# All attention units in one stage ahead of the matrix products, and split weights made through a ring to DRAM

### What does this kernel compute?

```python
# q, k, v: (4, 8, 768, 64); mem_k, mem_v: (4, 8, 8, 64); float32
for c in range(24):                       # chunks of 32 queries
    keys = mem_k + k[l_start:r_end]       # 8 memory keys, 16 left, 32, 8 right
    scores = scale * q_c @ k_full.T
    scores = scores - max(scores)
    a = exp(scores) / (sum(exp(scores)) + 1e-09)
    out[c] = a @ v_full
x = out as (3072, 512)
h = x @ w1_in;  g = h - tanh(h);  x = g @ w1_out            # 512 -> 2048 -> 512
h = x @ w2_in;  g = max(h, 0) + alpha * min(h, 0);  out = g @ w2_out
```

### What was edited?

All 48 attention units run first, in one pipelined stage: TensorE does scores(n), turn(n-3) and mix(n-4) in one step. ScalarE takes both PSUM results, GpSimd normalizes, and the row sums come from a `reduce_sum` of VectorE where they came from `accum_out` of the exponentials. The attention output of the later blocks goes to DRAM and is loaded per block. The split weights are made as pieces of 128x256 in a ring of four (`pw`), stored to DRAM, and every operand buffer is filled from there: 22 pieces in the attention stage, 66 in block 0, and the 88 of the second layer in blocks 1 and 2. The products use four banks.

```diff
+NI = NM + 4
+PW = 4
+def pieces_at(bk, p, i):
+    if bk == 0:
+        if p >= NP - 2:
+            return range(0)
+        at = [(NM * x) // NI for x in range(NI)]
+        return [NI * (p + 2) + x for x in range(NI) if at[x] == i]
+    if bk >= NB:
+        return range(0)
+    gap = (bk - 1) * NP * NM + NM * p + i
+    gaps = (NB - 1) * NP * NM
+    return [NI * NP + t for t in range(NI * NP) if t * gaps // (NI * NP) == gap]
...
-        m_ps = [bank(f"m_ps{p}") for p in range(2)]
...
+        m_ps = ps[0:4]
+        y_ps = ps[4:8]
+        far_ps = [ps[2], ps[3], ps[4], ps[5]]
+        s_ps = ps[0:3]
+        t_ps = ps[3:5]
+        x_ps = ps[5:7]
...
+            def keep_piece(e):
+                k, x = divmod(e, NI)
+                sp.wait_ge(pw_lo_ready, e + 1)
+                src = pw[:, e % PW, :, :].bitcast(F32)
...
+                sp.dma_start(dst, src).then_inc(pw_out[e % PW], 16)
...
             for bk in range(BLOCKS):
                 for p in range(NP):
                     for i in range(NM):
+                        for e in due:
+                            keep_piece(e)
+                        due = pieces_at(bk, p, i)
...
                         fill_wi(NM * pr + i + WIR)
...
+            for n in range(NU + 4):
+                if n < NU:
+                    scores(n)
+                elif n < NU + 3:
+                    product(0, n - NU)
+                if 3 <= n < NU + 3:
+                    turn(n - 3)
+                if n >= 4:
+                    mix(n - 4)
...
+            def high_piece(e):
+                k, x = divmod(e, NI)
...
+                if e >= PW:
+                    wait_piece_out(act, e - PW)
+                act.copy(pw[:, e % PW, 0, :], w_piece(e)).then_inc(pw_hi_ready, 1)
...
+            for n in range(NU + 4):
+                if 3 <= n < NU + 3:
+                    take_probT(n - 3)
+                if n >= 4:
+                    take_x(n - 4)
+                if 19 <= n < 19 + 4 * NM and (n - 19) % 2 == 0:
+                    m = (n - 19) // 2
+                    high_x(0, m // 2, m % 2)
+                if 2 <= n < 2 + 2 * NI:
+                    high_piece(n - 2)
+                if n < NU:
+                    exps(n)
...
             def inverse_sum(n):
                 dve.wait_ge(exp_ready, n + 1)
+                dve.reduce_sum(rows[:, n % 4, :], prob[:, n % P0, :, :], AX.X).then_inc(row_ready, 1)
+                dve.wait_ge(row_ready, n + 1)
...
+            def low_piece(e):
+                if e % NI == 0:
+                    sum_w(e // NI)
+                dve.wait_ge(pw_hi_ready, e + 1)
+                dve.tensor_tensor(pw[:, e % PW, 1, :], w_piece(e), pw[:, e % PW, 0, :].bitcast(F32),
+                                  ALU.subtract).then_inc(pw_lo_ready, 1)
...
+            for n in range(NU + 1):
+                if n < NU:
+                    mask_max(n)
+                if n >= 1:
+                    inverse_sum(n - 1)
+                if 2 <= n < 2 + 2 * NI:
+                    low_piece(n - 2)
+                if 20 <= n < 28:
+                    sum_x(0, (n - 20) // 2, (n - 20) % 2)
+                if 21 <= n < 21 + 4 * NM and (n - 21) % 4 == 0:
+                    low_x(0, (n - 21) // 4, 1)
```

More of the change, by code:

```diff
@@ L37 @@
 UB = TB // QB
+NU = NJ
 NM = 7
@@ L148, in build @@
         gs = sb("gs", P, [128, GR, 2, T], F32R)
+        A = P
+        prob = sb("prob", A, [128, P0, PAIRS, KEYS])
+        A += 4 * P0 * PAIRS * KEYS
+        probT = sb("probT", A, [KEYS, 2, PAIRS, 128])
+        A += 4 * 2 * PAIRS * 128
+        mask = sb("mask", A, [128, 3, KEYS])
+        A += 4 * 3 * KEYS
+        ident = sb("ident", A, [128, 128])
+        A += 4 * 128
+        nmax = sb("nmax", A, [128, 4, PAIRS])
+        rows = sb("rows", A + 64, [128, 4, PAIRS])
+        pden = sb("pden", A + 128, [128, 4, PAIRS])
+        prcp = sb("prcp", A + 192, [128, 4, PAIRS])
+        assert A + 256 <= P + 4 * GR * 2 * T
         P += 4 * GR * 2 * T
@@ L182, in build @@
         P += 4 * 2 * DM
-        def bank(name):
-            return ctx.enter_context(nc.psum_tensor(name, [128, 512], F32))
-        m_ps = [bank(f"m_ps{p}") for p in range(2)]
[L188 to L195, removed]
+        pw = sb("pw", P, [128, PW, 2, 256], F32R)
+        P += 4 * PW * 512
+        ps = [ctx.enter_context(nc.psum_tensor(f"bank{b}", [128, 512], F32)) for b in range(8)]
+        m_ps = ps[0:4]
[4 more added lines that the diff above has]
+        x_ps = ps[5:7]
         def sem(name):
@@ L203, in build @@
         mask_ready = sem("mask_ready")
[L204 to L207, removed]
+        qk_in = [sem(f"qk_in{s}") for s in range(QK0)]
+        v_in = [sem(f"v_in{s}") for s in range(V0)]
         alpha_in = sem("alpha_in")
-        wi_raw_in = sem("wi_raw_in")
+        wi_raw_in = [sem(f"wi_raw_in{s}") for s in range(2)]
         wo_raw_in = [sem(f"wo_raw_in{s}") for s in range(2)]
         wi_in = [sem(f"wi_in{s}") for s in range(WIR)]
-        wi_out = [sem(f"wi_out{s}") for s in range(WIR)]
         wo_in = [sem(f"wo_in{s}") for s in range(WOR)]
-        wo_out = [sem(f"wo_out{s}") for s in range(WOR)]
+        pw_out = [sem(f"pw_out{s}") for s in range(PW)]
+        xs_out = [sem(f"xs_out{s}") for s in range(2)]
         x_in = sem("x_in")
@@ L264, in wait_gate, with wait_piece_out, half @@
                 eng.wait_ge(g2_ready, 4 * (pr - NB * NP) + j + 1)
-        def piece(c):
+        def wait_piece_out(eng, e):
+            eng.wait_ge(pw_out[e % PW], 16 * (e // PW + 1))
+        def half(c):
             return slice(256 * c, 256 * c + 256)
@@ L274, in x_operand, with w_piece @@
             if i in T_OF:
-                return xt[:, T_OF[i], :, piece(c)]
+                return xt[:, T_OF[i], :, half(c)]
             return {0: x_half(0, 0, c), 4: x_half(1, 0, c), 6: x_half(1, 1, c)}[i]
-        def w_operand(i):
-            return wi_raw[:, A_OF[i], :] if i in A_OF else w_sum[:, S_OF[i], :]
+        def w_piece(e):
+            k, x = divmod(e, NI)
+            if x < NM:
+                return wi_raw[:, k % 2, A_OF[x], :] if x in A_OF else w_sum[:, S_OF[x], :]
+            return wo_raw[:, (x - NM) // 2, half((x - NM) % 2)]
         block = ctx.enter_context(nc.Block())
@@ new lines, in load_wo_raw @@
+            def load_wo_raw(k):
+                if k >= 1:
+                    sp.wait_ge(pw_lo_ready, NI * k)
+                for e in range(2):
+                    src = (w1_out if k < NP else w2_out)[2 * (k % NP) + 1 - e, :, :]
+                    sp.dma_start(wo_raw[:, e, :], src).then_inc(wo_raw_in[e], 16)
+            def keep_piece(e):
+                k, x = divmod(e, NI)
+                sp.wait_ge(pw_lo_ready, e + 1)
+                src = pw[:, e % PW, :, :].bitcast(F32)
+                if x < NM:
+                    dst = wi_scratch[NM * k + x, :, :, :]
+                else:
+                    dst = wo_scratch[2 * k + 1 - (x - NM) // 2, :, :, half((x - NM) % 2)]
+                sp.dma_start(dst, src).then_inc(pw_out[e % PW], 16)
+                if x == NM - 1 and k + 2 < 2 * NP:
+                    load_wi_raw(k + 2)
+                if x == NI - 1 and k + 1 < 2 * NP:
+                    load_wo_raw(k + 1)
@@ L341, in fill_wo, with store_x, load_x @@
             def fill_wo(n):
-                if n not in wo_fill:
-                    return
                 blk, r = divmod(n, 2 * FT)
                 f = tile_of(r)
[L346 to L351, removed]
+                if n >= WOR:
+                    sp.wait_ge(g_used, n - WOR + 1)
+                if blk % NB == 0 and r < FT:
+                    k = NP * (blk // NB) + f // 2
+                    for c in range(2):
+                        wait_piece_out(sp, NI * k + NM + 2 * (1 - f % 2) + c)
                 sp.dma_start(wo[:, n % WOR, :, :].bitcast(F32), wo_scratch[(blk // NB) * FT + f, :, :, :])\
                     .then_inc(wo_in[n % WOR], 16)
+            def store_x(g):
+                sp.wait_ge(x_ready, XG * g + XG)
+                sp.dma_start(x_scratch[:, :, bass.ds(XG * QB * g, XG * QB)], xs[:, g % 2, :, :])\
+                    .then_inc(xs_out[g % 2], 16)
+            def load_x(bk):
+                sp.wait_ge(x_lo_ready, x_lo_count(bk - 1))
+                if bk == 1:
+                    sp.wait_ge(x_lo0_ready, NM)
+                if bk < NB:
+                    for s in range(2):
+                        sp.wait_ge(xs_out[s], 16 * (NU - UB) // XG // 2)
+                    src = x_scratch[:, :, bass.ds(TB * bk, TB)]
+                else:
+                    for s in range(2):
+                        sp.wait_ge(y_out[s], 16 * 4 * (bk - NB + 1))
+                    src = y_scratch[:, :, bass.ds(TB * (bk - NB), TB)]
+                sp.dma_start(x_raw[:, :, :], src).then_inc(x_in, 16)
             def store_y(bk, ph, d):
@@ L362, in store_y @@
                 sp.dma_start(dst, stages[s][:, :]).then_inc(y_out[s], 16)
[L364 to L372, removed]
```

(239 more changed lines are left out.)

405 lines of the change are left out of this document (91 added, 314 removed).

### What did one profiled run look like?

How to read it: one execution, slowest core, us unless ns; L and a number is a source line. 1 busy time by engine, 2 the same in 40 slices (tenths; PEclk the granted TensorE clock), 3 DMA queues, 4 the chain that set the end, 5 groups by cost and what they waited for, 6 DMA issues and landing times.

```text
span 1164.1 us, 17309 instructions
## 1 busy us (share of the span) xinstructions
PE 1115.9 (96%) x6048; PEld 900.2 (77%) x6048; DVE 686.2 (59%) x1139; ACT 408.8 (35%) x1037; POOL 364.0 (31%) x333
## 2 busy tenths in 40 slices
PE   6769999999999999999999999999999999999998
PEld 5646777787777778888888777778788888788887
DVE  6775767573444457233364778786466684566651
ACT  5546566542444445222243333234111132111121
POOL 2437575600534340255532455420011100111100
PEclk9769999999999999999999999999999999999999
DMA  9526877675766656675646876576665565665554
GB/s 262 182 96 235 263 252 258 228 272 185 231 192 213 194 180 225 213 271 188 222 164 239 289 252 231 212 264 227 218 238 189 189 233 188 208 198 196 171 178 170
DMA packets 103957, 250.72 MB, mean 215 GB/s; under 512 B 11712, under 2 KB 11712, under 8 KB 103872
## 3 DMA queue, kind: packets, MB, share of 16 engines
q1 hardware_dynamic: 103872, 249.62, 64.2%
HBM read 190.85 MB, written 58.72 MB: 214 GB/s over the span
## 4 chain that ended last, share of the span: by engine, by line
PE 83%; DVE 4%; DMA 3%; issue 1%; SPq 1%; POOL 1%; DVEq 0%; ACT 0%
PE m_ps L578 13%; PE m_ps L579 12%; PE m_ps L580 12%; PE y_ps L578 10%; PE y_ps L579 10%; PE y_ps L580 10%; DMA wi_raw<-in_moe_w_in 3%; PE s_ps L542 2%; PE s_ps L578 2%; PE s_ps L580 2%; PE t_ps L580 2%; PE t_ps L579 2%; PE s_ps L579 2%; PE t_ps L578 2%; PE t_ps L555 2%; DVE h L992 1%
## 5 line engine op out<-in xcount | busy, mean ns | idle before, releaser
L992 DVE TENSOR_TENSOR h<-m_ps,h 128x512 f32<-128x512 f32 x336 | 227.2, 688 | 254.1 <-PE m_ps L580 251.9
L578 PE MATMUL m_ps<-xc_hi,wi 128*128 128x512 f32 x672 | 276.6, 412 | 17.1 <-DVE h L992 13.9
L579 PE MATMUL m_ps<-xc_lo,wi 128*128 128x512 f32 x672 | 267.1, 397 | 0.0
L580 PE MATMUL m_ps<-xc_hi,wi 128*128 128x512 f32 x672 | 266.5, 397 | 0.0
L578 PE MATMUL y_ps<-gs,wo 128*128 128x512 f32 x576 | 225.1, 391 | 0.0
L579 PE MATMUL y_ps<-gs,wo 128*128 128x512 f32 x576 | 225.0, 391 | 0.0
L580 PE MATMUL y_ps<-gs,wo 128*128 128x512 f32 x576 | 224.6, 390 | 0.0
L488 POOL TENSOR_TENSOR gs<-h,gs 128x512 fp32r<-128x512 f32 x96 | 125.3, 1306 | 315.1 <-ACT gs L801 314.0
L578 PEld LDWEIGHTS m_ps<-xc_hi,wi 128*128 128x128 f32 x672 | 128.9, 192 | 53.7 <-DVE h L992 21.2
L580 PEld LDWEIGHTS m_ps<-xc_hi,wi 128*128 128x128 f32 x672 | 129.0, 192 | 28.6
L579 PEld LDWEIGHTS m_ps<-xc_lo,wi 128*128 128x128 f32 x672 | 128.8, 192 | 23.9
(11 more groups left out here) (74 smaller groups left out, 1262.4 us busy)
## 6 DMA issues: line engine op xcount, KB each, us to landing
wo<-wo_scratch SPq DMA_DIRECT2D x160, 512.0 KB, 4.1
wi<-wi_scratch SPq DMA_DIRECT2D x224, 256.0 KB, 2.8
wi_scratch<-wi SPq DMA_DIRECT2D x112, 256.0 KB, 3.9
wo_scratch<-wo SPq DMA_DIRECT2D x32, 512.0 KB, 2.9
qk_sb<-in_qk SPq DMA_DIRECT2D x32, 320.0 KB, 3.7
wi_raw<-in_moe_w_in SPq DMA_DIRECT2D x16, 512.0 KB, 5.1
wo_raw<-in_moe_w_out SPq DMA_DIRECT2D x32, 256.0 KB, 4.0
v_sb<-in_v SPq DMA_DIRECT2D x32, 192.0 KB, 3.8
```

The lines of the kernel that those rows point to most:

```text
L578: pe.matmul(dst, w_h, x_h, start=start, stop=False)
L579: pe.matmul(dst, w_h, x_l, start=False, stop=False)
L580: return pe.matmul(dst, w_l, x_h, start=False, stop=stop)
L992: return dve.tensor_tensor(h[:, pr % 2, dst, :], m_ps[(NM * pr + i) % 2][:, :], h[:, pr % 2, src, :], ALU.add)
```

### What were the times without the change?

| what | value |
|---|---|
| time, median of 3 | 1164.23 us |
| profiled execution, its own time | 1166.0 us |
| its span | 1164.1 us |
| TensorE busy | 1115.9 us (96%), 6048 instructions |
| VectorE busy | 686.2 us (59%) |
| ScalarE busy | 408.8 us (35%) |
| GpSimd busy | 364.0 us (31%) |
| DMA | 250.72 MB, mean 215 GB/s |
| chain that ended last, by engine | PE 83%, DVE 4%, DMA 3% |

### What did the forecast say?

TensorE was taken to bound the kernel almost everywhere, with transfers a near bound in the attention stage. Attention 155, large matmuls 975, block 0's ring 10 and remaining loss 10 summed to 1150 us, range 1130 to 1172.

### What happened to the run time?

The edit cost 1.6% of the run time.

The kernel became slower: 1183.17 us (median of four runs, 1178.94 to 1186.36) against 1164.01 us before, a ratio of 1.0163 with a 95% interval of 1.0123 to 1.0202. The profiled execution took 1178.94 us, the quickest of the four, over a span of 1177.2 us. The forecast was 1150 us.

What follows compares the result with a forecast made beforehand.

Steps and rivals of the forecast that it cites:

- the cost of the ring in block 0: Block 0: 11 pieces a pair through four slots make a pair 16.5 us against 14.9, about 10 us more over six pairs.
- the bytes of the attention stage: Attention stage: loads of 48 units, weight pieces and stores come to about 43 MB.
- What the attention stage costs: Opening stage of 48 units: 2.9 us a unit, 140 us, about 150 with filling; 155 us taken.
- The bound by transfers: Attention stage: about 43 MB at 280 GB/s take 154 us, a bound as near as the units' work.
- The fear that the clock would fall to half: Attention stage: thin TensorE load halves the clock, 3.4 us a unit and more, stage about 180 us.
- The large matmuls: Whole kernel: 4320 on TensorE at 0.226 us each need about 975 us, whatever the change does.
- The stall at the second layer's weights: Where these weights are made, 453 matmuls took 120 us in place of 102; this stall goes.
- The loss behind block 0's near part: Outside the attention stage and block 0's ring: perhaps 10 us of loss stays.
- The three steps: Attention stage at 155 us, about 10 us more for block 0's ring, perhaps 10 us of remaining loss.
- The strongest way to the other side: Attention stage at half clock takes about 180 us, the kernel 1175 us; slower by over 0.2% had chance 0.19.

### Why was the prediction wrong?

**The main cause.** The changed kernel is 19 us slower because in block 0 the split weights go through a ring of four pieces, each slot of which is free only when its store has landed in DRAM. Once in a pair ScalarE stood 6.0 to 7.2 us before a full ring (36.7 us in all with the shorter waits), VectorE stood behind it in order with the next sum, and TensorE's product banks stayed full. With seven slots and nothing else changed the kernel took 1159.7 us in place of 1183.2, and was 0.4% faster than before (ratio 0.9964, 0.9944 to 0.9984). That one number turns the verdict. TensorE's wait for the sums of block 0 went from 16.2 to 1.8 us with it.

**The step that failed.** It is the cost of the ring in block 0. The prediction saw the ring and gave it "about 10 us more": a store that lands after 3.7 us, a slot back after some 6 us, 1.5 us for a piece, 16.5 us for a pair. Two things in that sum were wrong.
- The 3.7 us came from the opening of the kernel before, where its weight stores met other traffic. From 160 to 260 us, in block 0, the median was 5.9 us for the stores of input weights, and the ones in the chain that ended last took 5.8 to 7.2 us. Two loads of 256 KB, two of 512 KB and one of 256 KB were issued just ahead of them. The Trainium skill, page "DMA: Bandwidth & Descriptors", section "Queues, rings and completion order", says that each DMA engine consumes the descriptors of one ring in order. The traces are in line with it: a store of 64 KB behind those loads landed after 6.6 us, a store of 256 KB after 4.0 us where the last three of those loads were cut to a quarter.
- The pieces are not spread evenly. With seven slots, where hardly anything holds them, seven of the eleven casts of weight pieces of a pair come within 8.8 us of its 17.7 us, so the mean of 1.5 us for a piece hides one wait of 6 to 7 us with four slots.

A pair took 21.6 us, not 16.5 us. Between the last attention matmul and the end of block 0's near part (its products and their near projections) 45.4 us were lost where 10 were forecast. Seven slots took 24 us of these away. Of the 21 us that stayed, 3.1 us lie at the start, where TensorE stood while ScalarE and VectorE waited for the last stores of attention output; with seven slots they are the same 3.1 us.

**The bytes.** The prediction counted the bytes of the attention stage (43 MB) but not those of block 0: 6.8 MB in a pair would be 457 GB/s at 14.9 us a pair. They are a second and smaller cost: with seven slots, fills cut to a quarter of their bytes gave another 7.9 us, 1151.9 us against 1159.7.

**What the attention stage costs.** 155 us were forecast. The stage ended at 142 us with 4 us of large matmuls in it, so it cost 138 us. The bound by transfers that was drawn from 280 GB/s was too tight: from 20 to 120 us the queue moved 340 GB/s, and DMA was busy throughout. The fear that the clock would fall to half was not borne out as a stage: it was 0.87 in the mean of these 100 us. This step missed by 17 us on the good side.

**What was right.** The large matmuls stayed at 0.2256 us where nothing held them (266 in 60 us from 760 to 820 us, as before the change). The stall at the second layer's weights went, 527 matmuls in 120 us in place of 453. The loss behind block 0's near part fell from about 38 to 19 us: 931.4 us less 855.5 us of large matmuls and 38 us of attention before, 874.7 less 855.5 after. The forecast had allowed about 10 for it, so 9 us more were lost there. The three steps add up to the profiled span: 1150 - 17 + 35 + 9 = 1177 us. So the gain in the attention stage hid a part of the miss in block 0.

**The strongest way to the other side** was given as a slow clock in the attention stage and 1175 us. The time came out on that side and near that number, but by another way.

**What stays open.** The median of the four timed runs is 4 us above the profiled one; no trace of a slower run is there to tell where. Their spread of 7.4 us says little about this kernel, as 24 later runs of the kernel before spread over 8.9 us. With seven slots and short fills a pair still took 16.9 us against 14.9; what holds the last 2 us was not isolated. One candidate was not tested: once in each pair ScalarE waited 3.3 us for VectorE's weight sums (16.6 us in all, with seven slots and short fills too), and two of these sums took 1.5 us in place of 0.4 while GpSimd worked.

### What carries over to other kernels?

A ring that is freed by a store needs as many slots as pieces are made in the time from writing a slot to its landing, in the densest stretch of the making and behind the largest loads that are issued ahead of the store, not in the mean. Work that may wait for such a ring should not stand in an engine's order ahead of what empties TensorE's banks. When work moves from one stage to another, count the bytes of every stage that it touches, also of the one that it leaves.

### What did the runs show of the hardware that was not expected?

With seven slots in the ring the DMA engines moved 401 to 406 GB/s through the 80 us from 180 to 260 us, in loads of 256 and 512 KB and stores of 256 KB. In the kernel before, 335 GB/s was the most in any 5 us of the first 100 us, and 394 GB/s (845 to 850 us) in any 5 us of the whole span; no stretch of it held such a rate.

```profile
180.00:200.00 20.00, 17.52 (x74) 13.39 (x73) 16.15 (x25) 8.22 (x20) 9.99 (x9) 1.00 1.05 404
200.00:220.00 20.00, 17.66 (x76) 13.79 (x75) 17.03 (x29) 8.75 (x22) 9.33 (x7) 1.00 1.06 401
220.00:240.00 20.00, 18.52 (x82) 15.00 (x81) 16.28 (x28) 8.29 (x21) 8.19 (x7) 1.00 1.05 406
240.00:260.00 20.00, 18.50 (x80) 14.49 (x78) 11.38 (x17) 8.00 (x18) 13.92 (x11) 1.00 1.05 403
```

The clock followed the waits. It was 0.86 in the mean from 160 to 260 us with four slots, 1.00 with seven. A part of what the ring cost came as matmuls at half clock: right after a wait for the gates, from 205.6 to 208.6 us, they started 0.43 us apart, and 0.23 us apart from 209 us on.

VectorE's first sum of the raw weights of each pair took 1.50 us in the median in block 0 and 0.39 us in the attention stage, for the same 128x256. The timeline of the changed kernel has two of them, then GpSimd over the same time:

```profile
208.00 1.50 DVE L832 TENSOR_TENSOR w_sum<-wi_raw 128x256 f32<-128x256 f32 x1
209.43 1.51 DVE L833 TENSOR_TENSOR w_sum<-wi_raw 128x256 f32<-128x256 f32 x1
210.86 0.41 DVE L835 TENSOR_TENSOR w_sum<-w_sum,wi_raw 128x256 f32<-128x256 f32 x1
```

```profile
207.76 2.90 POOL L466 TENSOR_TENSOR g_far<-h,th 128x512 f32<-128x512 f32 x2
```

Each slow sum began while one of GpSimd's two subtractions ran, and the first sum after GpSimd's end took 0.41 us again. The Trainium skill, page "SBUF — State Buffer", section "SBUF: two separate sides", says that the pair of ports that VectorE and GpSimd share is held for a whole instruction and the other engine waits; the trace agrees, as the 1.50 us less 0.39 us of work leave 1.1 us of waiting, about what was left of the subtraction.
